# Building the second mixture's maps from raw fp32 weights with column-tiled matmuls

### What is the reference?

```python
x = attention(q, k, v)                       # (2304, 512)
x = soft_moe(x, phi, w1, w2)                 # c @ slot_out: (2304, 32) @ (32, 512)

def _moe2_ref(x, w_gate, w1, w2):            # E = 8, D = 512, F = 1024
    logits = x @ w_gate
    logits = logits - logits.max()
    P = np.exp(logits)
    for _ in range(8):                       # Sinkhorn
        P /= P.sum(1, keepdims=True) + 1e-09
        P /= P.sum(0, keepdims=True) + 1e-09
        P *= N / E
    out = np.zeros((N, D), dtype=np.float32)
    for e in range(E):
        h = np.maximum(x @ w1[e], 0.0)
        ye = h @ w2[e]
        out += P[:, e:e + 1] * ye
    return out
```

### What was edited?

The map is made from raw fp32 w1 and fp32 `sT`: four matmuls, one for each 128 rows of D, each with 32 columns of `sT` into its own 32-row quadrant of one bank. The four quadrants are partial sums: ScalarE copies the first (`tsum`), VectorE adds the other three, ScalarE writes the sum's high part to two quadrants of `tst`, and VectorE the low part to the other two. `cT` now has its low part in quadrants 1 and 3, `tst` in 2 and 3. No w1 is split. At the start the two maps of expert 0 come first, and the gate, its logits and the maximum behind them, between the first `hidden` steps. The first Sinkhorn iteration comes after the fourth `hidden`. `("map", e, c)` and `("sum", e, c)` stand where the map stood, `("split", e, c)` one tile later.

```diff
@@ -103,13 +103,14 @@
         order.extend(("add", n) for n in waiting)
         waiting.clear()
 
-    order.append(("w1", 0, 1))
-    order.append(("map", 0, 0))
+    order.extend([("map", 0, 0), ("map", 0, 1), ("sum", 0, 0), ("gate",), ("split", 0, 0), ("sum", 0, 1), ("split", 0, 1),
+                  ("logits",), ("hidden", 0, 0), ("hidden", 0, 1), ("peak", 0), ("w2", 0, 0), ("hidden", 0, 2), ("peak", 1),
+                  ("w2", 0, 1), ("hidden", 0, 3), ("peak", 2)])
+    order.extend(("w2", 0, f) for f in (2, 3))
     sinkhorn()
-    order.append(("map", 0, 1))
-    for f in range(FT):
+    for f in range(4, FT):
         order.extend([("hidden", 0, f), ("w2", 0, f)])
-        if f % 3 == 2:
+        if f == 5:
             sinkhorn()
     n = 0
     for g in range(NG):
...
@@ -131,17 +132,15 @@
                 if g <= 1 and f in (2, 6):
                     sinkhorn()
                 if f == 3 and more and ci == NC - 2 and t in (0, 2):
-                    order.append(("map", e_ + 1, t // 2))
-                    if t == 0:
-                        order.append(("w1", e_ + 1, 1))
+                    order.extend([("map", e_ + 1, t // 2), ("sum", e_ + 1, t // 2)])
+                if f == 1 and more and ci == NC - 2 and t in (1, 3):
+                    order.append(("split", e_ + 1, t // 2))
                 if more and last_chunk and t == nt - 1:
                     order.append(("w2", e_ + 1, f))
             waiting.append(n)
             n += 1
             if not left[0]:
                 add()
-            if more and ci == 2 and t == 0:
-                order.append(("w1", e_ + 1, 0))
     return order
 
 
...
@@ -189,7 +188,7 @@
     first.close()
 
     cT = sb(whole, "cT", [P, N], F32R)
-    sT = sb(whole, "sT", [P, KT, P], F32R)
+    sT = sb(whole, "sT", [P, KT, P])
     share = sb(whole, "share", [P, P])
     s_p = sb(whole, "s_p", [P, D])
     assert N + KT * P + P + D >= 3 * NLOAD * S
...
@@ -388,9 +378,7 @@
             elif before < SOFT:
                 w.wait_ge(s_down, x_ + 1)
             elif before % 2 == 0:
-                w.wait_ge(s_w1h, 2 * x_ + 2)
-                w.wait_ge(s_w1l, 2 * x_ + 1)
-                w.wait_ge(s_w1lv, 1)
+                w.wait_ge(s_T, 2 * x_ + 2)
             else:
...
@@ -569,40 +549,34 @@
                 e.activation(cT[:, 4 * QT * g:4 * QT * (g + 1)], bank[6 + g % 2][:, 0:4 * QT], ACT.Copy).then_inc(s_cTh, 1)
 
 
-        def w1_high(e_, c):
-            hi_, _ = w1_parts(e_, c)
-            w.wait_ge(*loaded(unit1(e_)))
-            if e_:
-                w.wait_ge(s_T, 2 * e_ + 1 if c else 2 * e_)
-            e.activation(hi_, w1_of(unit1(e_))[:, :, BANK * c:BANK * (c + 1)], ACT.Copy).then_inc(s_w1h, 1)
-
         w.wait_ge(s_down, E)
         e.activation(s_p[:, :], bank[5][:, :], ACT.Copy).then_inc(s_sp, 1)
-        w.wait_ge(s_stmm, 1)
-        e.activation(sT[:, :, :], b0v, ACT.Copy).then_inc(s_sth, 1)
-        w.wait_ge(s_st, 1)
-        w1_high(0, 0)
-        w.wait_ge(s_gwmm, 1)
-        e.activation(gw[:, :], bank[1][:, 0:E], ACT.Copy).then_inc(s_gwh, 1)
-        w.wait_ge(s_gmax, 3)
-        e.activation(mat, bank[4][:, 0:TT * E].rearrange("p (t e) -> p t e", e=E), ACT.Exp,
-                     bias=one[:, 2:3]).then_inc(s_pexp, 1)
         for step in DENSE:
-            if step[0] == "w1":
-                w1_high(*step[1:])
-            elif step[0] == "map":
+            if step[0] == "map":
                 _, e_, c = step
                 w.wait_ge(s_T, 2 * e_ + c + 1)
+                if e_:
+                    w.wait_ge(s_Tl, 2 * (2 * (e_ - 1) + c + 1))
+                e.activation(tsum[:, c, :], map_bank(e_, c)[quadrant[0], :], ACT.Copy).then_inc(s_Tq, 1)
+            elif step[0] == "split":
+                _, e_, c = step
+                w.wait_ge(s_Tsum, 3 * (2 * e_ + c + 1))
                 if e_ >= 2:
                     w.wait_ge(s_z, FT * NC * (e_ - 1))
-                e.activation(tst[:, e_ % 2, BANK * c:BANK * (c + 1)], map_bank(e_, c)[:, :], ACT.Copy).then_inc(s_Th, 1)
+                for i in range(2):
+                    e.activation(tst[quadrant[i], e_ % 2, BANK * c:BANK * (c + 1)], tsum[:, c, :], ACT.Copy).then_inc(s_Th, 1)
+            elif step[0] == "gate":
+                w.wait_ge(s_gwmm, 1)
+                e.activation(gw[:, :], bank[1][:, 0:E], ACT.Copy).then_inc(s_gwh, 1)
+            elif step == ("peak", 2):
+                w.wait_ge(s_gmax, 3)
+                e.activation(mat, bank[4][:, 0:TT * E].rearrange("p (t e) -> p t e", e=E), ACT.Exp,
+                             bias=one[:, 2:3]).then_inc(s_pexp, 1)
             elif step[0] == "hidden":
                 _, g, f = step
                 n, wd = FT * g + f, P * CHUNKS[g % NC][1]
                 w.wait_ge(s_z, n + 1)
-                if g == 1:
-                    w.wait_ge(s_T, 2)
-                elif g >= 2:
+                if g >= 2:
                     w.wait_ge(s_y, y_count(g - 2))
                 e.activation(h_hi[:, g % 2, f, 0:wd], bank[n % 3][:, 0:wd], ACT.Relu).then_inc(s_zh, 1)
             elif step[0] == "w2":
...
@@ -799,24 +773,14 @@
                 e.reciprocal(cstat[:, 1, :], cstat[:, 0, :]).then_inc(s_crec, 1)
             g = e_ - FIRST_TURN
             if g >= 0:
-                cols, rr = slice(4 * QT * g, 4 * QT * (g + 1)), slice(SLOTS, 2 * SLOTS)
+                cols = slice(4 * QT * g, 4 * QT * (g + 1))
                 w.wait_ge(s_cTh, g + 1)
-                e.tensor_tensor(cT[rr, cols], bank[6 + g % 2][rr, 0:4 * QT], cT[rr, cols], ALU.subtract).then_inc(s_cT, 1)
-
-
-        w.wait_ge(s_sth, 1)
-        e.tensor_tensor(sT[:, :, lo_block], b0v[:, :, lo_block], sT[:, :, lo_block], ALU.subtract).then_inc(s_st, 1)
-        w.wait_ge(s_st, 1)
-        w.wait_ge(s_gwh, 1)
-        e.tensor_tensor(gw[lo_rows, :], bank[1][lo_rows, 0:E], gw[lo_rows, :], ALU.subtract).then_inc(s_gw, 1)
-        w.wait_ge(s_glog, 1)
-        e.tensor_reduce(one[:, 0:1], bank[4][:, 0:TT * E], AX.X, ALU.max).then_inc(s_gmax, 1)
-        w.wait_ge(s_gmm, 1)
-        e.tensor_reduce(one[0:1, 1:2], bank[6][0:1, 0:P], AX.X, ALU.max, negate=True).then_inc(s_gmax, 1)
-        w.wait_ge(s_gmm, 2)
-        e.tensor_copy(one[:, 2:3], bank[6][:, 0:1]).then_inc(s_gmax, 1)
-        w.wait_ge(s_pexp, 1)
-        w.wait_ge(s_eps, 2)
+                for rr in (quadrant[1], quadrant[3]):
+                    e.tensor_tensor(cT[rr, cols], bank[6 + g % 2][rr, 0:4 * QT], cT[rr, cols], ALU.subtract).then_inc(s_cT, 1)
+
+
+        w.wait_ge(s_stmm, 1)
+        e.tensor_copy(sT[:, :, :], b0v).then_inc(s_st, 1)
 
         def sinkhorn_rows():
             step_done(e.tensor_reduce(rows, prob[:, 0:TT, :], AX.X, ALU.add))
...
@@ -824,18 +788,38 @@
             step_done(e.tensor_tensor(mat, mat, rows.unsqueeze(2).broadcast_to([P, TT, E]), ALU.mult))
             e.tensor_reduce(cols_, prob[:, :, 0:E].rearrange("p t e -> p e t"), AX.X, ALU.add).then_inc(s_cols, 1)
 
-        sinkhorn_rows()
         for step in DENSE:
-            if step == ("w1", 0, 1):
-                hi_, lo_ = w1_parts(0, 1)
-                w.wait_ge(s_w1h, 2)
-                e.tensor_tensor(lo_, w1_of(unit1(0))[:, :, BANK:2 * BANK], hi_, ALU.subtract).then_inc(s_w1lv, 1)
-            elif step[0] == "map":
+            if step[0] == "sum":
+                _, e_, c = step
+                for i in range(1, 4):
+                    if i == 1:
+                        w.wait_ge(s_Tq, 2 * e_ + c + 1)
+                    else:
+                        w.wait_ge(s_Tsum, 3 * (2 * e_ + c) + i - 1)
+                    e.tensor_tensor(tsum[:, c, :], map_bank(e_, c)[quadrant[i], :], tsum[:, c, :], ALU.add).then_inc(s_Tsum, 1)
+            elif step[0] == "split":
                 _, e_, c = step
                 cols = slice(BANK * c, BANK * (c + 1))
-                w.wait_ge(s_Th, 2 * e_ + c + 1)
-                e.tensor_tensor(tst[lo_rows, e_ % 2, cols], map_bank(e_, c)[lo_rows, :], tst[lo_rows, e_ % 2, cols],
-                                ALU.subtract).then_inc(s_Tl, 1)
+                w.wait_ge(s_Th, 2 * (2 * e_ + c + 1))
+                for i in (2, 3):
+                    e.tensor_tensor(tst[quadrant[i], e_ % 2, cols], tsum[:, c, :], tst[quadrant[0], e_ % 2, cols],
+                                    ALU.subtract).then_inc(s_Tl, 1)
+            elif step[0] == "gate":
+                w.wait_ge(s_gwh, 1)
+                e.tensor_tensor(gw[lo_rows, :], bank[1][lo_rows, 0:E], gw[lo_rows, :], ALU.subtract).then_inc(s_gw, 1)
+            elif step[0] == "logits":
+                w.wait_ge(s_glog, 1)
+                e.tensor_reduce(one[:, 0:1], bank[4][:, 0:TT * E], AX.X, ALU.max).then_inc(s_gmax, 1)
+            elif step == ("peak", 0):
+                w.wait_ge(s_gmm, 1)
+                e.tensor_reduce(one[0:1, 1:2], bank[6][0:1, 0:P], AX.X, ALU.max, negate=True).then_inc(s_gmax, 1)
+            elif step == ("peak", 1):
+                w.wait_ge(s_gmm, 2)
```

(96 more changed lines are left out.)

### What did one profiled run look like?

How to read it: one execution, slowest core, us unless ns; L and a number is a source line. 1 busy time by engine, 2 the same in 40 slices (tenths; PEclk the granted TensorE clock), 3 DMA queues, 4 the chain that set the end, 5 groups by cost and what they waited for, 6 DMA issues and landing times.

```text
span 1186.0 us, 14917 instructions
## 1 busy us (share of the span) xinstructions
PE 1143.5 (96%) x5905; PEld 900.0 (76%) x5905; DVE 556.5 (47%) x1049; ACT 387.8 (33%) x1027; POOL 252.0 (21%) x191
## 2 busy tenths in 40 slices
PE   5999998897999999999999999999999999999998
PEld 3776676445788888888888888888888888888887
DVE  4889896436533433353335334433433353335331
ACT  3766674124222323232214223222322232223220
POOL 5676562114011201120202111111201120302000
PEclk9999999897999999999999999999999999999999
DMA  4986631792101100110011020101100110000111
GB/s 130 269 253 225 198 98 44 314 428 83 64 1 71 55 17 1 71 72 1 10 62 71 1 72 1 71 1 71 32 41 1 71 71 1 1 1 19 45 45 54
DMA packets 16213, 92.85 MB, mean 78 GB/s; under 512 B 2352, under 2 KB 2608, under 8 KB 12048
## 3 DMA queue, kind: packets, MB, share of 16 engines
q1 hardware_dynamic: 15136, 77.21, 18.8%
q10 hardware_dynamic: 1008, 14.68, 3.4%
HBM read 87.17 MB, written 4.72 MB: 77 GB/s over the span
## 4 chain that ended last, share of the span: by engine, by line
PE 89%; DVE 7%; issue 2%; ACT 2%; DMA 0%; POOL 0%; SPq 0%; DVEq 0%; ACTq 0%
PE bank L1168 23%; PE bank L1170 22%; PE bank L1169 22%; PE bank L1144 6%; PE bank L891 2%; PE bank L1082 1%; PE bank L934 1%; PE bank L1130 1%; PE bank L1131 1%; PE bank L1049 1%; PE bank L902 1%; DVE stat L731 1%; PE bank L955 1%; PE bank L943 1%; DVE pl L638 1%
## 5 line engine op out<-in xcount | busy, mean ns | idle before, releaser
L1168 PE MATMUL bank<-w_hi,h_hi 128*128 128x512 f32 x1152 | 455.3, 395 | 1.4 <-DVE acc L865 1.4
L1170 PE MATMUL bank<-w_hi,h_lo 128*128 128x512 f32 x1152 | 452.0, 392 | 0.0
L1169 PE MATMUL bank<-w_lo,h_hi 128*128 128x512 f32 x1152 | 449.4, 390 | 0.0
L851 DVE SCALAR_TENSOR_TENSOR h_lo<-bank,h_hi 128x512 fp32r<-128x512 f32 (+1 forms) x320 | 203.7, 637 | 486.7 <-ACT h_hi L607 486.7
L607 ACT ACTIVATE h_hi<-bank 128x512 fp32r<-128x512 f32 (+1 forms) x320 | 177.7, 555 | 590.2 <-PE bank L1144 590.2
L1170 PEld LDWEIGHTS bank<-w_hi,h_lo 128*128 128x128 f32 x1152 | 216.3, 188 | 51.8
L1168 PEld LDWEIGHTS bank<-w_hi,h_hi 128*128 128x128 f32 x1152 | 216.6, 188 | 48.2 <-DVE acc L865 1.9
L1169 PEld LDWEIGHTS bank<-w_lo,h_hi 128*128 128x128 f32 x1152 | 216.7, 188 | 47.6
L473 POOL TENSOR_TENSOR w_lo<-ring,w_hi 128x2048 fp32r<-128x2048 f32 x15 | 69.1, 4608 | 446.3 <-ACT w_hi L577 446.3
L1144 PE MATMUL bank<-cT,tst 128*128 128x512 f32 (+1 forms) x320 | 120.1, 377 | 1.3 <-DVE h_lo L851 1.3
L483 POOL TENSOR_TENSOR w_lo<-ring,w_hi 128x512 fp32r<-128x512 f32 x36 | 54.6, 1540 | 258.4 <-ACT w_hi L615 257.9
(11 more groups left out here) (137 smaller groups left out, 845.3 us busy)
## 6 DMA issues: line engine op xcount, KB each, us to landing
ring<-in_wts SPq DMA_DIRECT2D x25, 2048.0 KB, 8.5
ring<-in_wts ACTq DMA_DIRECT2D x7, 2048.0 KB, 9.8
vwin<-in_vwin SPq DMA_DIRECT2D x16, 336.0 KB, 4.2
qT<-in_q SPq DMA_DIRECT2D x16, 288.0 KB, 3.2
kz<-in_k SPq DMA_DIRECT2D x32, 144.0 KB, 3.9
vraw<-in_vpool SPq DMA_DIRECT2D x16, 288.0 KB
out<-acc SPq DMA_DIRECT2D x18, 256.0 KB, 2.0
mask<-in_mask SPq DMA_DIRECT2D x1, 229.5 KB, 4.1
```

The lines of the kernel that those rows point to most:

```text
L851: e.scalar_tensor_tensor(out=h_lo[:, g % 2, f, 0:wd], in0=bank[n % 3][:, 0:wd], scalar=0.0, in1=h_hi[:, g % 2, f, 0:wd], op0=ALU.max, op1= ...
L1168: e.matmul(b[:, :], h_hi[:, g % 2, f, rows_], w2_hi[:, f, :], start=(f == 0), stop=False)
L1169: e.matmul(b[:, :], h_hi[:, g % 2, f, rows_], w2_lo[:, f, :], start=False, stop=False)
L1170: mm = e.matmul(b[:, :], h_lo[:, g % 2, f, rows_], w2_hi[:, f, :], start=False, stop=(f == FT - 1))
```

### How long did it take before?

| | before |
|---|---|
| time, median of 3 (range) | 1193.93 us (1191.11 to 1201.08) |
| time of the profiled execution, and its span | 1187.75 us, 1186.0 us |
| TensorE busy | 1143.5 us, 96% |
| VectorE, ScalarE, GpSimd busy | 556.5, 387.8, 252.0 us |
| chain that ended last, by engine | PE 89%, DVE 7%, ACT 2% |
| granted TensorE clock, 230 to 265 us | 1.00 |
| 265 to 280 us | 0.66 |
| 280 to 300 us | 0.83 |
| from 300 us on | 1.00 |

### Did it help?

New time over old: 0.9921, so faster.

The kernel takes 1185.76 us (median of 13 runs, 1181.45 to 1193.81) where the kernel before, run beside it, takes 1197.85 us (13 runs, 1190.95 to 1201.21). The ratio is 0.9921, 95% interval 0.9899 to 0.9944: 9.5 us faster, between 6.7 and 12.1. (The two medians lie 12.1 us apart, at the edge of this interval; the two means lie 9.6 us apart, and the text goes by the ratio.)

The account below looks back on a forecast made before the run. Behind the start the prediction took TensorE to bound the kernel. Saving 14 us on fourteen maps and 3 us at the start, 17 us together, gave 1177 us, range 1168 to 1188.

Parts of the forecast that it names:

- 14 us for shorter maps on TensorE: Maps of experts 1 to 7: fourteen maps, each 1.0 us shorter on TensorE, save 14 us.
- VectorE's five passes over 32x512 for each map: Three additions and two subtractions per map, near 0.69 us each, end some 15 us before use; VectorE has room.
- 0.86 us for one: Four tiled matmuls of one map, priced by the first mixture's two halves in 1.72 us, against about 1.87 us before.
- a switch of weights shows 0.4 us at each map: Part of the strongest contrary case, in the maps: 8 us remain, 1186 us; chance 0.18 for within 1%.
- 3 us gained: Start of the kernel: the first result matmul comes near 288 us instead of 290.8.
- The late start of Sinkhorn: Start of the kernel: the new order starts Sinkhorn some 5 us later; in the contrary case this eats the start's gain.
- About 6 us: Start of the kernel: length of the sum-and-split chain, which the new order fills with the gate logits.

Follow-up runs that it names:

- the second sum late: Kernel after, with expert 0's second-half sum and split put behind the gate's maximum and first Sinkhorn rows; ratio to the kernel before 0.9963 (0.9925 to 1.0002).

### Why was the prediction right in direction and forecast nearly twice the gain?

**The main cause, right in kind.** The forecast of 17 us was 14 us for shorter maps on TensorE and 3 us at the start; 9.5 us were measured. The gain comes from TensorE's shorter maps in a stretch that TensorE bounds, the one from the first result matmul to the end (the stream below). With everything else of the change in place, giving the maps of experts 1 to 7 eight full-width matmuls again lengthened the time from the first result matmul to the end from 888.9 to 898.1 us, 9.2 us, and brought the ratio to the old kernel from 0.9921 back to 0.9993. From `s_p`, the copy that ends the first mixture, to the end that kernel takes 921.6 us, the kernel before 920.2 and the kernel after 912.4: the shorter maps give 9.2 us, and all the rest of the change costs 1.4. The stream shows nothing of 69 us less work on GpSimd and 46 us more on VectorE: VectorE's five passes over 32x512 for each map fit in as predicted.

**The step that failed: "0.86 us for one", so 1.0 us saved a map and 14 us in all.** The forecast priced the four tiled matmuls of a map by the first mixture, 0.86 us against 1.87 us for the eight full-width ones. But there tiled matmuls follow tiled ones. Among full-width matmuls a map takes 1.20 us, so it saves 0.67 us, and the fourteen save 9.4 us. The missing 0.34 us is paid at the change of tiling: the weights of the next full-width matmul load only when the tiled ones have ended (0.84 us idle), where they otherwise load under the running matmul. With both halves of a map made in one go, which halves the changes, the stream was 2.7 us shorter; one full-width fp32 matmul in place of the four tiled ones, with the same columns to stream, takes 0.87 us, so it is not the change between fp32 and fp32r. The prediction named this way to lose ("a switch of weights shows 0.4 us at each map") but only as the unlikely case that would leave 8 us and 1186 us, at a chance of 0.18 for a change within 1%; that is nearly what came. The Trainium skill, "TensorEngine Tiling (Array Packing)", section "Key Properties", says that changing the tiling mode drains the engine. The trace agrees in that weights load only after the tiled matmuls have ended, at 0.34 us for the way there and back.

**Left out of the sum: the clock.** The prediction took durations at the start as they stood. The new order leaves TensorE idle for longer (11.7 us busy of 23.5 from `s_p` to the first result, 16.1 of 24.8 before), and the granted clock from the first result to 330 us fell from 0.97 to 0.88, a mean of its levels of 2.4 GHz (1.00) and 1.2 GHz (0.50, granted from 282 us to the first result). By an estimate, the length of that stretch times the missing share of the clock (33.1 x 0.12 less 39.4 x 0.03), that took back 2.8 us. With 41 matmuls of ones in the lull the clock stayed at 1.00 and the stream was 3.0 us shorter. In the timed runs that gain does not show (ratio 0.9905 against 0.9921).

**Mis-sized: "3 us gained" at the start.** It was 1.3 us (24.8 to 23.5). The late start of Sinkhorn, seen as 5 us, was 5.8 us; the first row sums start 17.3 us behind `s_p` where they started 11.5 us behind it. The two halves' sums and splits pass between ScalarE and VectorE for 10.4 us, while the maximum of the logits waits in VectorE's queue and TensorE for it, 4.07 us. "About 6 us" of chain held for one half; the second half behind it was not counted. Nor was GpSimd counted: VectorE's first multiplication of Sinkhorn, on the path to the first result, takes 1.28 us beside GpSimd's subtraction in place of 0.31 us alone. With the start in the old order the same new maps need 29.4 us, 4.6 us more than the old maps did, so the new order gains 5.9 at the start, and 3.0 up to the end of the run. Putting the maximum ahead of the second half did not help: 26.4 us, with a wait of 7.0 us for the second half instead, of which 2.0 us are again GpSimd beside VectorE.

**The ledger.** From the forecast's 17 us: 4.6 for the changes of tiling (14 less 9.4), 2.8 for the clock and 1.7 at the start leave 7.9 us; the two profiles show 7.8 from the end of the first mixture to the end of the run. That these terms meet the measured sum so closely is partly luck, for the clock's term is an estimate: after the change it takes 4.0 us from the stream by the estimate, and filling the lull brought back 3.0. The timed runs say 9.5 us, between 6.7 and 12.1. Whether the rest is scatter or something of the change ahead of that point stays open, though the clock ahead of it, from 0.77 to 0.94 between 180 and 240 us in code that the change leaves alone, is scatter enough. The time at which the first mixture ends runs from 266.8 to 284.1 us over seven profiles with the same code up to there, and is 265.8 us in the one profile of the kernel before. The added cT subtractions are not the place: from the first mixture's first w1 matmul to its end it is 44.1 us before and 44.2 us after. The time itself, 1185.76 us, lies inside the forecast's 1168 to 1188, which says little: the range reaches down to a gain of 6 us, and the kernel before itself took 1197.85 us beside it, 3.9 us more than in the three runs that the forecast started from.

### What carries over to other kernels?

Column tiling paid here (1.20 us a map for 1.87), but price it where it will stand. In a stream of full-width matmuls each run of tiled ones costs its own 0.86 us and 0.34 us for the two changes, so put them together: eight in one go took 2.05 us, twice four 2.40. Moving work off TensorE onto a chain of other engines cost nothing that shows in the stream, but did at a start that waits for it; there also look at what TensorE does meanwhile, for the clock that fell in the lull was paid for behind it, and whether GpSimd works beside VectorE's chain.

### What was not expected of the hardware?

- The change between full-width and column-tiled matmuls stops the loading of weights ahead: 0.09 us on the way in, 0.11 us on the way out, and 1.00 us for the four tiled matmuls where 0.86 us was seen among their like.
- A full-width fp32 128x512 matmul fits among fp32r ones, its weights loaded ahead: 0.87 us against 0.23 us for one of those, about the 0.86 us that four tiled ones take among their like.
- VectorE's operations with two inputs in SBUF stretch when GpSimd subtracts at the same time. `mat * rows` (128x144) takes 0.31 us alone and up to 1.28 us after the change beside GpSimd's `w2_lo` (0.60 and 0.62 us before the change, also beside GpSimd); the 32x512 subtraction of `tst` takes 0.68 us alone and up to 1.78 us with the second sum late. With one input in PSUM they do not: with the second sum late an addition of 32x512 starts 0.6 us before GpSimd's subtraction ends, and the three in a row take 2.13 us as everywhere; a `h_lo` of 128x256 that runs wholly beside GpSimd after the change takes 0.42 us, as without it. The Trainium skill, "SBUF — State Buffer", section "Who interferes with whom", says that a VectorE instruction with two SBUF inputs contends with a GpSimd instruction that reads SBUF, and one with at most one SBUF input does not; the trace agrees, by these numbers.
